# Probabilities of the last eight groups turned by VectorE after a trip through DRAM, with values two steps behind

### Which function is being tuned?

```python
def _attn_ref(q, k, v):                      # block 32, window 16
    k_sum = k.reshape(B, H, nb, block, D).max(axis=3)
    v_sum = v.reshape(B, H, nb, block, D).mean(axis=3)
    scores_l = scale * np.matmul(q, k.transpose(0, 1, 3, 2))
    mask_l = np.abs(pos[:, None] - pos[None, :]) < window
    scores_s = scale * np.einsum('bhsd,bhnd->bhsn', q, k_sum) + np.log(block)
    a = softmax(np.concatenate([np.where(mask_l, scores_l, -1e9), scores_s], -1))
    return np.matmul(a, np.concatenate([v, v_sum], axis=2))

def _moe_ref(x, g_ln, w_ch1, w_ch2):         # w_ch1 512 x 2048, w_ch2 2048 x 512
    xn = (x - mu) / np.sqrt(var + 1e-06) * g_ln
    return x + np.maximum(xn @ w_ch1, 0.0) @ w_ch2

def _moe2_ref(x, w_theta, w_tok_r, w_tok_i, w_ch):
    theta = x @ w_theta
    y = w_tok_r @ (x * cos(theta)) + w_tok_i @ (x * sin(theta))   # over tokens
    u = x + y
    return u + np.maximum(u @ w_ch, 0.0)
```

### What does the change do?

The probabilities of groups 16 to 23 are stored to DRAM as they come out of the exponential and loaded back as 32 x 32 squares in turned places; one transpose of squares on VectorE (p_swap) then completes the turn and writes probT. TensorE's transposes and ScalarE's copy are gone for these groups. Their values matmuls run two steps behind the scores in place of one, so step 5 has none and the last are in step 13. The tile prob is widened from 120 to 128 columns, the last eight zeroed at the start. The second layer's tiles 1 to 3 are stored and reloaded two and three steps into the block before theirs, and tile 0 is turned by TensorE.

```diff
--- before.py
+++ after.py
@@ -51,6 +51,7 @@
     GROUPS = QT // GROUP
     QB = GROUP // 2
     N_GROUPS = PAIRS * GROUPS
+    LEAD_GROUPS = N_GROUPS // B
     ST = S // P
     TT = B * ST
     FT = F // P
@@ -68,6 +69,9 @@
     ln_split = nc.dram_tensor("ln_split", [CT, P, D], F32, kind="Internal").ap()
     x2_split = nc.dram_tensor("x2_split", [TT, P, D], F32, kind="Internal").ap()
     u_split = nc.dram_tensor("u_split", [TT - 1, P, D], F32, kind="Internal").ap()
+
+    PT = LEAD_GROUPS + 4
+    p_split = nc.dram_tensor("p_split", [N_GROUPS - PT, P, GROUP * P], F32, kind="Internal").ap()
 
     base = nc.sbuf_base + (-nc.sbuf_base) % 64
 
@@ -125,7 +129,8 @@
     g_row = at("g_row", [P, D], F32, XT + 73728)
     ln_a = at("ln_a", [P, 2, D], F32, XT + 75776)
     ln_lead = at("ln_lead", [P, CT, D], F32, XT + 16384)
-    prob = at("prob", [P, 2, GROUP, SCOLS], F32, XT + 79872)
+    prob = at("prob", [P, 2, GROUP, P], F32, XT + 79872)
+    p_sq = [at(f"p_sq{i}", [P, GROUP * P], F32, 26112 + 12288 + 2048 * i) for i in range(2)]
 
 
     ln_sq = at("ln_sq", [P, D], F32, LOW + 5 * 2048)
@@ -189,6 +194,7 @@
     abs_done, trig_done, z_done = sem("abs_done"), sem("trig_done"), sem("z_done")
     zs_hi, zs_lo = sem("zs_hi"), sem("zs_lo")
 
+    p_out, p_back, p_swapped = sem("p_out"), [sem(f"p_back{i}") for i in range(2)], sem("p_swapped")
     ln_out, ln_back, x2_out, x2_back = sem("ln_out"), sem("ln_back"), sem("x2_out"), sem("x2_back")
     x2_late = [sem(f"x2_late{i}") for i in range(CT - 1)]
     u_out, u_back = sem("u_out"), sem("u_back")
@@ -231,9 +237,19 @@
 
     SCALED_AT = {0: LEAD // GROUPS + 1, 2: LEAD // GROUPS + 2, 5: LEAD // GROUPS + 3}
 
+    def turned_at(s):
+
+        return LEAD - 1 + s if LEAD - 1 + s < PT else None
+
     def valued_at(s):
 
-        return LEAD - 1 + s if LEAD - 1 + s < N_GROUPS else None
+        if turned_at(s) is not None:
+            return turned_at(s)
+        return LEAD - 2 + s if PT <= LEAD - 2 + s < N_GROUPS else None
+
+    def value_step(n):
+
+        return n - LEAD + (1 if n < PT else 2)
 
     def w1_of(m):
 
@@ -275,7 +291,7 @@
 
     def by_trip(t):
 
-        return t < TT and t not in (CT, 2 * CT)
+        return t < TT and t % CT != 0
 
     def trips_before(t):
 
@@ -452,18 +468,29 @@
             def trip_x2(s):
 
                 c, q = s // FT, s % FT // BODY
-                if c == 1 and s % BODY == 1:
-                    store_x2(q)
-                    reload_x2(q)
-                if c == 2 and s % BODY == 3 and q < CT - 1:
-                    store_x2(CT + q + 1)
-                if c == 2 and s % BODY == 0 and q >= 1:
-                    reload_x2(CT + q)
+                t = CT * (c - 1) + q + 1
+                if c >= 1 and q < CT - 1 and s % BODY == 2:
+                    store_x2(t)
+                if c >= 1 and q < CT - 1 and s % BODY == 3:
+                    reload_x2(t)
+
+            def trip_p(n):
+
+                sp.wait_ge(exp_done, n + 1)
+                sp.dma_start(p_split[n - PT], prob[:, n % 2].rearrange("p e k -> p (e k)")).then_inc(p_out, 16)
+                sp.wait_ge(mm1_done, 3)
+                if n >= PT + 2:
+                    sp.wait_ge(p_swapped, n - PT - 1)
+                sp.wait_ge(p_out, 16 * (n - PT + 1))
+                for sj in range(P // SQUARE):
+                    sp.dma_start(square(p_sq[n % 2], sj), squares(p_split[n - PT])[sj]).then_inc(p_back[n % 2], 16)
 
             for s in range(5, 2 * FT):
                 load_w(s + 2, s % 2)
                 trip_x2(s)
-                if s == 5:
+                if PT <= LEAD + s - 1 < N_GROUPS:
+                    trip_p(LEAD + s - 1)
+                if s == 6:
                     place_means(6)
                     place_means(7)
                 if s == 12:
@@ -659,6 +686,7 @@
                 if s == FT - 1:
 
                     pool.wait_ge(th_hi, 1)
+                    pool.wait_ge(p_swapped, N_GROUPS - PT)
                     pool.tensor_tensor(th[:, 1], th_raw[:, :, :], th[:, 0].bitcast(F32), ALU.subtract).then_inc(th_lo, 1)
                 if r == 3 and c >= 1:
                     rotate(i - CT)
@@ -704,9 +732,11 @@
 
                 act.wait_ge(lowest, GROUP * n + GROUP)
                 if n >= 2:
-                    act.wait_ge(p_turned, n - 1)
+                    act.wait_ge(p_turned, min(n - 1, PT))
+                if n >= PT + 2:
+                    act.wait_ge(p_out, 16 * (n - PT - 1))
                 for e in range(GROUP):
-                    last = act.activation(prob[:, n % 2, e], low[:, n % 2, e], ACT.Exp, scale=-1.0,
+                    last = act.activation(prob[:, n % 2, e, 0:SCOLS], low[:, n % 2, e], ACT.Exp, scale=-1.0,
                                           bias=row_low[:, n % 2, e:e + 1])
                 last.then_inc(exp_done, 1)
 
@@ -807,8 +837,8 @@
                 if s == 1:
                     relu_high(s)
                     w_high(s + 2, (s + 2) % 4)
-                if valued_at(s) is not None:
-                    keep_p(valued_at(s))
+                if turned_at(s) is not None:
+                    keep_p(turned_at(s))
                 if s >= 2:
                     relu_high(s)
                 if s in SCALED_AT:
@@ -1001,17 +1031,20 @@
                     pe.wait_ge(p_kept, n)
                 to = probT_bank(n)
                 for e in range(GROUP):
-                    mm = pe.transpose(to[0:SCOLS, e * P:(e + 1) * P], prob[:, n % 2, e], ident[:, :])
+                    mm = pe.transpose(to[0:SCOLS, e * P:(e + 1) * P], prob[:, n % 2, e, 0:SCOLS], ident[:, :])
                 mm.then_inc(p_turned, 1)
 
             def values(n):
 
                 i, g = n // GROUPS, n % GROUPS
-                pe.wait_ge(p_kept, n + 1)
-                if 1 <= n < LEAD:
+                if n < PT:
+                    pe.wait_ge(p_kept, n + 1)
+                else:
+                    pe.wait_ge(p_swapped, n - PT + 1)
+                if 1 <= n < LEAD or n >= PT:
                     pe.wait_ge(attn_out, n)
-                if n >= LEAD and n - LEAD + 1 in LN_STEPS:
-                    pe.wait_ge(xT_lo, LN_STEPS[n - LEAD + 1] + 1)
+                if n >= LEAD and value_step(n) in LN_STEPS:
+                    pe.wait_ge(xT_lo, LN_STEPS[value_step(n)] + 1)
                 if g == 0:
                     pe.wait_ge(v_in[i % 4], 128 * (i // 4 + 1))
                     if i < 5:
@@ -1064,9 +1097,8 @@
                         pe.wait_ge(xT_lo, 1)
                 else:
 
-                    pe.wait_ge(p_kept, N_GROUPS if n >= CT + 2 else LEAD + 9 + n - CT)
-                    if n == CT + 3:
-                        pe.wait_ge(attn_out, N_GROUPS)
+                    step = [a for a in LN_STEPS if LN_STEPS[a] == n][0]
+                    pe.wait_ge(attn_out, valued_at(step - 1) + 1)
                     pe.wait_ge(xT_lo, n)
                 turn(ln_bank(n), lambda k: ln_buf(n)[:, k * P:(k + 1) * P]).then_inc(ln_turned, 1)
 
@@ -1159,8 +1191,8 @@
                     values(valued_at(s))
                     continue
                 hidden(s, 0)
-                if valued_at(s) is not None:
-                    turn_p(valued_at(s))
+                if turned_at(s) is not None:
+                    turn_p(turned_at(s))
                 hidden(s, 1)
                 if s in LN_STEPS:
                     ln_turn(LN_STEPS[s])
@@ -1175,8 +1207,8 @@
                 c, i, r = s // FT, s // BODY, s % BODY
                 hidden(s, 0)
                 hidden(s, 1)
-                if s == 2 * FT + 1:
-                    x2_turn(CT)
+                if r == 1 and not by_trip(i - CT):
+                    x2_turn(i - CT)
                 project(s - 1, 0)
                 project(s - 1, 1)
                 if r == 2:
@@ -1260,6 +1292,7 @@
 
             for j in (0, QT - 1):
                 dve.memset(vwin[0:WCOLS, :, j, :, 0:DH], 0.0)
+            dve.memset(prob[:, :, :, SCOLS:P], 0.0)
             dve.memset(kT[:, :, 0:KCOL0], 0.0)
             dve.memset(kT[:, :, KCOL0 + S:KCOL0 + S + 16], 0.0)
             dve.memset(vwin[:, :, :, :, DH:DH + 1], 1.0).then_inc(zeroed, 1)
@@ -1390,6 +1423,12 @@
                 dve.wait_ge(ln_back, 64 * (n - 2 * CT + 1))
                 dve.wait_ge(x2T_lo, n - 2 * CT + 1)
                 dve.transpose(ln_bank(n)[:, :], ln_sq[:, :]).then_inc(ln_turned, 1)
+
+            def p_swap(n):
+
+                dve.wait_ge(p_back[n % 2], 64 * ((n - PT) // 2 + 1))
+                dve.wait_ge(pv_done, n - 1)
+                dve.transpose(probT[:, n % 2].rearrange("p e n -> p (e n)"), p_sq[n % 2][:, :]).then_inc(p_swapped, 1)
 
             def x2_swap(t):
 
@@ -1514,6 +1553,8 @@
                 if s == 1:
                     lowest_of(beside(s))
                 hidden_low(s)
+                if valued_at(s) is not None and valued_at(s) >= PT:
+                    p_swap(valued_at(s))
                 if swapped_at(s) is not None:
                     swap_qk(swapped_at(s))
```

### Where does the old version spend its time?

The page is one execution under the profiler, slowest core; times in us unless marked ns, Lnnn a source line. Parts: engine busy times, 40 slices in busy tenths (PEclk is TensorE's granted clock), DMA queues, the critical chain, the costliest instruction groups (busy, mean ns, idle before and its releaser), DMA issues.

```text
span 519.7 us, 9072 instructions
## 1 busy us (share of the span) xinstructions
PE 506.5 (97%) x3428; PEld 412.3 (79%) x3428; DVE 254.8 (49%) x611; ACT 202.6 (39%) x394; POOL 221.2 (43%) x186
## 2 busy tenths in 40 slices
PE   7998999999999999999999999999999999999997
PEld 6777877777778788878777888788888888788886
DVE  3788734436352444545456666573436541832223
ACT  1778554455445235352535455453322120500000
POOL 3115552832345748584848587664504111000000
PEclk9899999999999999999999999999999999999999
DMA  9977979442223454353456999997647755776661
GB/s 175 180 170 157 214 141 232 77 130 82 80 84 128 130 148 140 104 141 102 141 135 144 284 277 297 250 295 272 256 106 227 195 173 158 226 251 202 191 209 45
DMA packets 189059, 90.30 MB, mean 174 GB/s; under 512 B 148120, under 2 KB 172952, under 8 KB 187288
## 3 DMA queue, kind: packets, MB, share of 16 engines
q1 hardware_dynamic: 174754, 75.28, 56.9%
q10 hardware_dynamic: 13462, 11.82, 7.4%
q0 software_dynamic: 800, 2.62, 1.3%
HBM read 70.12 MB, written 19.14 MB: 172 GB/s over the span
## 4 chain that ended last, share of the span: by engine, by line
PE 80%; DVE 7%; DMA 6%; issue 2%; SPq 2%; ACTq 1%; ACT 1%; POOL 1%; POOLq 0%; DVEq 0%
PE bank L915 69%; PE bank L989 3%; PE bank L1025 3%; DMA ln_sq<-ln_split 2%; PE bank L1004 2%; DMA tokT<-tok_split 1%; DMA qk_nat<-in_q 1%; ACTq L852 1%; DVE x L1481 1%; PE bank L952 1%; DVE turn_r L1436 1%; PE bank L921 1%; SPq L381 1%; DVE hs L1501 1%; DMA w_raw<-in_moe_w_ch 1%
## 5 line engine op out<-in xcount | busy, mean ns | idle before, releaser
L915 PE MATMUL bank<-w2s,hs 128*128 128x512 f32 x576 | 144.2, 396 | 1.7 <-DVE hs L1501 1.7
L915 PE MATMUL bank<-xT,w1s 128*128 128x512 f32 (+1 forms) x588 | 139.4, 383 | 0.0
L915 PEld LDWEIGHTS bank<-w2s,hs 128*128 128x128 f32 x576 | 105.8, 188 | 25.6 <-DVE hs L1501 3.6
L915 PEld LDWEIGHTS bank<-xT,w1s 128*128 128x128 f32 x588 | 106.6, 188 | 20.9 <-DVE xT L1415 0.2
L613 POOL TENSOR_TENSOR w1s<-w_raw,w1s 128x512 fp32r<-128x512 f32 x47 | 62.7, 1334 | 113.2 <-ACT w2s L745 113.1
L915 PE MATMUL bank<-zs,tokT 128*128 128x512 f32 x432 | 100.7, 390 | 0.2 <-DMA tokT<-tok_split 0.2
L915 PEld LDWEIGHTS bank<-zs,tokT 128*128 128x128 f32 x432 | 80.8, 188 | 18.1 <-DMA tokT<-tok_split 1.0
L615 POOL TENSOR_TENSOR w2s<-w_raw,w2s 128x512 fp32r<-128x512 f32 x48 | 68.9, 1436 | 0.0
L1501 DVE SCALAR_TENSOR_TENSOR hs<-bank,hs 128x512 fp32r<-128x512 f32 x48 | 33.0, 688 | 72.2 <-ACT hs L798 72.2
L798 ACT ACTIVATE hs<-bank 128x512 fp32r<-128x512 f32 x48 | 28.6, 595 | 60.0 <-PE bank L915 60.0
L669 POOL DMA_DIRECT2D out<-y_out x10 | 5.8, 578 | 96.8 <-DVE y_out L1552 96.8
(11 more groups left out here) (118 smaller groups left out, 538.1 us busy)
## 6 DMA issues: line engine op xcount, KB each, us to landing
w_raw<-in_moe_w_ch SPq DMA_DIRECT2D x96, 256.0 KB, 3.3
tokT<-tok_split SPq DMA_DIRECT2D x12, 1536.0 KB, 7.2
tok_split<-tokT ACTq DMA_DIRECT2D x12, 768.0 KB, 5.1
u_split<-u SPq DMA_DIRECT2D x11, 256.0 KB, 2.2
u_sq<-u_split SPq DMA_DIRECT2D x44, 64.0 KB, 2.4
vwin<-in_v SPq DMA_DIRECT2D x15, 176.0 KB
x_split<-x SPq DMA_DIRECT2D x10, 256.0 KB, 3.4
x_sq<-x_split SPq DMA_DIRECT2D x40, 64.0 KB, 3.8
```

The costliest lines, as they stand in the source:

```text
L915: mm = pe.matmul(dst, lhs(a), rhs(b), start=first and i == 0, stop=last and i == 2)
```

### What were the times without the change?

| | |
|---|---|
| time, median of 3 runs | 516.98 us (516.65 to 517.51) |
| profiled execution | 521.49 us, span 519.7 us |
| TensorE matmul busy | 506.5 us, 97% |
| VectorE, ScalarE, GpSimd busy | 254.8, 202.6, 221.2 us |
| chain that ended last | 80% TensorE, 7% VectorE, 6% DMA |
| 139.0 to 147.0 us (steps 11, 12) | TensorE 8.00 busy, VectorE 4.83, ScalarE 3.59, DMA share 0.20 |
| 147.0 to 155.0 us | TensorE 7.73 busy, VectorE 3.65, ScalarE 2.62, DMA share 0.31 |
| w_theta load issued | 151.06 us |

### What was expected?

The prediction took the first layer to be bound by TensorE and summed 516.98 - 2.4 (turns, net) + 1.4 (values waits) + 5.2 (step 15 stall) = 521.2 us. It predicted 521.0 us, range 517.5 to 523.5.

### What happened to the run time?

New time over old: 1.0282, so slower.

The changed kernel takes 532.1 us (median of 4 runs, 529.98 to 532.82) against 517.2 us before. The ratio is 1.0282, 95% interval 1.0251 to 1.0314. The forecast of 521.0 us had the direction and less than a third of the size. The traced execution spans 530.0 us; the traced one of before (519.7 us) was itself a long run, 4.5 us above the median ahead of it, so the two traces show 10.3 us of the 14.9 us.

A forecast was written before the change was run, and what follows sets the result against it.

The forecast's parts named there:

- What leaves TensorE: First layer: four transposes per group leave TensorE's queue, 0.35 us each group, giving back 2.8 us for eight groups.
- Waits of the values: Steps 12 and 13: VectorE's swap delays xT's low part, so values matmuls wait 0.7 us more each, 1.4 us together.
- The stall of step 15: Before step 15's hidden matmuls: weights behind the w_theta load come 5.8 us later, less 0.59 slack, stalling TensorE 5.2 us.
- the second layer's part: Second layer's first tile: turned by TensorE again instead of by a DRAM trip, costing 0.35 us of the gain.
- The rival: Step 15: w_theta holds weights up far less, or they land earlier; stall nearly goes, 515.5 us; chance of faster 0.1.

### Why was the prediction right on the direction and wrong on the size?

**Main cause, shown.** The change was 14.9 us slower (532.1 against 517.2) chiefly because it makes SyncE's in-order queue issue the weights of steps 15 and 46 too late. In the trace of the changed kernel step 15 starts 4.7 us late and its twelve matmuls then run at the lower clock, 5.03 in place of 2.72 us; step 46 starts 1.8 us late and keeps its pace. That is 8.8 of the 10.3 us by which the traced runs differ. The kernel before with only these two delays in it (the w_theta load and the weights behind it held until step 13; the second layer's trips one to two passes sooner) took 531.8 us against 519.0 beside it (ratio 1.0258), with no probability sent through DRAM; the changed kernel has the ratio 1.0282. Alone the first cost 8.0 us (525.5) and the second 7.5 us (525.0), against 517.5.

These two delays are enough for the loss, but they are not all that the queue costs. With both put right, and the probabilities' trips still on SyncE's queue, the changed kernel took 526.8 us against 517.5 (ratio 1.0137); with those trips issued by ScalarE too it took 520.0 against 519.0 (1.0012). The parts add up to more than the whole (12.8 and 9.3 us against 14.9), so no exact share of each is shown.

**What leaves TensorE: right in kind, too small.** The forecast took 0.35 us for a group's turn (its four transposes), from the start of the four transposes to the next matmuls. The hidden matmuls of a step take 3.20 us with them and 2.75 without: 0.45 us each, 3.6 us for eight in place of 2.8.

**Waits of the values: right for steps 12 and 13, wrong elsewhere.** The forecast added 1.4 us for the swap that stands ahead of xT's low part on VectorE. Steps 12 and 13 waited 0.9 us each, 0.3 of which was there before in step 12. It left out that the swap waits for its squares. SyncE's queue takes 7.2 to 8.7 us for one group's trip and the weights beside it, and 10.5 in the pass that also loads block means, while a step takes 7.2 to 7.7 us, and VectorE and TensorE, which wait in order, pass the wait on. In the changed kernel the values started 4.4 us late over five steps. With the w_theta load issued behind the weights of step 15, TensorE arrived 2 us earlier at step 6 in the traced run, and there the waits of steps 6 and 8 alone were 1.7 and 2.8 us and each brought slow matmuls. The exchange of turns against swaps is a wash at best: with the w_theta load behind the weights of step 15, the second layer's trips as before and the trips of the probabilities issued by ScalarE the kernel took 520.0 us against 519.0 (ratio 1.0012, 0.9978 to 1.0046); with the same trips on SyncE's queue it took 526.8.

**The stall of step 15: right, and its size nearly.** The last values matmuls move from step 12 to step 13, and with them the w_theta load that waits for them. The forecast read a slack of 0.59 us between the last low part of the weights and the matmuls that need it, let the load ahead of it slip by a step of 5.8 us, and had 5.2 us. It was 4.7 us. Moving that load behind the weights removed the stall, though the kernel still took 528.1 us, and in its trace the waits of steps 6 and 8 had grown; holding it in the kernel before made the stall (5.75 us).

**The step that failed: the clock and the second layer.** The forecast said of the stall that nothing fills it, and priced it at its length. It lacked the 2.3 us of half rate behind it, with the granted clock at 0.63 over that stretch. And it charged the second layer's part only with tile 0's transposes, 0.35 us. Its trips share the queue with the weights: a reload moved ahead of the weights of step 46, these were issued 7.8 in place of 11.2 us ahead of their use, and in the changed kernel step 46 started 1.8 us late; in the kernel before with this part alone it started 2.9 us late and then ran slow, and the part cost 7.5 us. Summed over the two traces, the forecast had 4.2 us; the lower clock adds 2.3, step 46 1.8, and the waits of the values 2.7 more than forecast, while the turns gave back 0.8 more and the stall was 0.5 shorter: 9.7 of the 10.3 us. The question that found the first stall, what now stands ahead of the weights in the queue, was not asked a second time.

**The rival** said that a w_theta load which holds up the weights less would bring 515.5 us. It did not: the weights could be used 7.3 us after they were issued behind that load (159.07 to 166.35), against 7.9 us before (151.54 to 159.45), so they came sooner by 0.6 us only.

What stays open: of the 7.5 us of the second layer's part alone, 4.7 us are seen at step 46. The rest are small waits (1.1 us ahead of the theta matmuls, 0.4 to 0.5 us in four steps), of which the trace of before has nearly as many and the trace with the w_theta load held has few; whether this part brings them is not shown. A wait of 3.9 us in the second layer with only the probabilities' trips in the kernel is not explained either.

### What carries over to other kernels?

When a change moves a transfer, or a wait for one, list for every later use of that queue what now stands ahead of it, and compare the issue time with the time at which its last consumer is due; here a slack of 0.6 us at step 15 and of 1.7 us at step 46 decided both stalls. Put a trip of store, wait and reload on a queue that no weight load shares: the kernel took 526.8 us with them on SyncE's queue and 520.0 on ScalarE's. ScalarE then does its own work later, so count that too. Price a stall of TensorE at its length and the slow matmuls behind it, here 1.5 to 2.4 us on top of stalls of 2.0 to 5.8; one of 1.8 us had none behind it.

### What did the runs show of the hardware?

- Short waits can bring the lower clock too. Behind a wait of 1.73 us of the values, six matmuls took 2.66 us in place of 1.66, with the granted clock at 0.69 (w_theta load behind the weights, step 6); behind waits of 1.43 us (step 10) and 1.62 us (step 46) of the changed kernel, matmuls kept their pace, at a granted clock of 1.00. So waits that differ by 0.1 us need not cost the same.
- The transfers did not have to carry less for the time to come back. The trips issued by ScalarE moved the same bytes. The Trainium skill, "DMA: Bandwidth & Descriptors", section "Issuing engines are not separate DMA queues", says that transfers of all engines run on the same 16 DMA engines and that starting them from several engines saves only the issuing sequencer's time, usually little beside the transfer. Here it was not little. The four reloads of one group hold a queue for 2.6 to 3.7 us, while one of them lands in 2.4 us (median), and the wait for the store's landing ahead of them, 3.1 to 3.8 us on SyncE's queue of the changed kernel, holds up whatever is next in it. With the trips issued by ScalarE the kernel took 520.0 us in place of 526.8; 5.2 us of it are seen in steps 1 to 18.
- A 1 MB load with the weights behind it took 7.3 us until the weights could be used (159.07 to 166.35), where the median load of weights lands in 3.4 us.
